# One level of Strassen's scheme in the first layer of seven of eight experts

## The diff under test

In experts 1 to 7 the product of the weights (hidden features x model dimensions) and the tokens (model dimensions x tokens) is taken by blocks of 2 x 2. A unit is now one part j of four (128 features of each half) and one batch c of two (768 tokens). The four blocks of weights are combined by GpSimd into S1 to S4, the four blocks of tokens once into T1 to T4 (T3 takes the place of B12), and seven products of six matmuls each go to four PSUM banks. P1 is copied to SBUF by ScalarE, and VectorE makes the sums u2, u3, c22, c21 and c12; three of the products accumulate on top of what stands in the bank. The first expert keeps the eight products, in the new units. Its order is H0 H1 H2 Y0 Y1 H3 Y2 ..., with a third buffer for the hidden features, and all four quarters of its first unit are placed in the last steps of the MLP. The gate's rounds now stand in VectorE's order within the hidden parts of the third unit. Expert 1 is written out, the loop runs over experts 2 to 7.

```diff
-        HT_E, YT_E = 2 * NCH * EHT, 2 * NCH * CT
-        def expert_plan():
+        UNITS = ((0, 0), (1, 0), (0, 1), (1, 1), (2, 0), (3, 0), (2, 1), (3, 1))
+        NU = len(UNITS)
+        YU = 2 * CT
+        QUARTERS = ((0, 0), (1, 1), (1, 0), (0, 1))
+        def expert_plan(e):
+            if isinstance(e, int) and e == 0:
+                plan = [("H", 0), ("H", 1), ("H", 2), ("Y", 0), ("Y", 1)]
+                for s in range(3, NU):
+                    plan += [("H", s), ("Y", s - 1)]
+                return plan + [("Y", NU - 1)]
             plan = [("H", 0)]
+            for s in range(1, NU):
+                plan += [("H", s), ("Y", s - 1)]
+            return plan + [("Y", NU - 1)]
...
+            def combined(b, slot, c, which, bank, start, done):
+                o = ps[:, bank, 0:HS]
+                xh, xl = x_operand(c, which)
+                for k in range(2):
+                    ah, al = (x[b][:, slot - 1, k, :] for x in (w1h, w1l))
+                    pe.matmul(o, ah, xh[:, k, :], start=(start and k == 0), stop=False, skip_group_check=True)
+                    pe.matmul(o, ah, xl[:, k, :], start=False, stop=False, skip_group_check=True)
+                    last = pe.matmul(o, al, xh[:, k, :], start=False, stop=(k == 1), skip_group_check=True)
+                last.then_inc(done, 1)
+            def expert_hidden(e, s):
+                j, c = UNITS[s]
+                b = j % 2
+                u, v = e * NU + s, (e - 1) * NU + s
+                pe.wait_ge(w1_lo, e * NJ + j + 1)
+                if isinstance(e, int) and s in (0, 2):
+                    pe.wait_ge(t_lo, 3 * c + 3)
+                pe.wait_ge(h_lo, 4 * (u - 1) + 1)
+                combined(b, A11, c, "B11", 0, True, p1_done)
+                pe.wait_ge(h_lo, 4 * (u - 1) + 2)
+                combined(b, S2, c, T2, 1, True, p6_done)
+                pe.wait_ge(h_lo, 4 * (u - 1) + 3)
+                combined(b, S3, c, "T3", 2, True, p7_done)
+                pe.wait_ge(h_lo, 4 * (u - 1) + 4)
+                combined(b, S1, c, T1, 3, True, p5_done)
+                pe.wait_ge(p1_copied, v + 1)
+                combined(b, A12, c, "B21", 0, False, p2_done)
+                pe.wait_ge(u3_done, v + 1)
+                combined(b, A22, c, T4, 2, False, p4_done)
+                pe.wait_ge(c22_done, v + 1)
+                combined(b, S4, c, "B22", 3, False, p3_done)
...
-                    elif f == FT - 3:
-                        pe.wait_ge(x2_lo, DT)
-                        expert_hidden(0, 0, 0)
+                    else:
+                        plain_quarter(0, f + AHEAD - FT)
                     mlp_out(c, f)
...
+            def expert_out(e, s):
+                j, c = UNITS[s]
+                u = e * NU + s
+                b, hb = j % 2, hbuf(e, s)
+                pe.wait_ge(h_lo, 4 * (u + 1))
+                pe.wait_ge(w2_lo, e * NJ + j + 1)
+                for i in range(YU):
+                    at_least(pe, y_added, u * YU + i - 3)
+                    if isinstance(e, int) and e == 0 and s == 0 and i == 0:
+                        pe.wait_ge(sk_step, 1)
+                    o = ps[:, 4 + (s * YU + i) % 4, :]
+                    thalf, t = i // CT, i % CT
+                    for fh in range(2):
+                        lh, ll = (x[hb][:, fh, thalf, t * P:(t + 1) * P] for x in (hh, hl))
+                        pe.matmul(o, lh, w2h[b][:, fh, :], start=(fh == 0), stop=False)
+                        pe.matmul(o, lh, w2l[b][:, fh, :], start=False, stop=False)
+                        last = pe.matmul(o, ll, w2h[b][:, fh, :], start=False, stop=(fh == 1))
+                    last.then_inc(y_done, 1)
+            def first_expert():
+                for kind, s in expert_plan(0):
+                    if kind == "Y":
+                        expert_out(0, s)
+                        continue
+                    for q in range(4):
+                        if s == 1 and q == 2:
                             for gc in range(NCH):
                                 gate_rows(gc)
+                        if s == 2 and q == 0:
+                            gate_fold()
+                        if s > 0:
+                            plain_quarter(s, q)
...
+            def combine(e, s):            # VectorE
+                v = (e - 1) * NU + s
+                b0, b1, b2, b3 = (ps[:, q, 0:HS] for q in range(4))
+                dve.wait_ge(p6_done, v + 1)
+                dve.wait_ge(p1_copied, v + 1)
+                dve.tensor_tensor(u2[:], b1, p1s[:], ALU.add).then_inc(u2_done, 1)
+                dve.wait_ge(p7_done, v + 1)
+                dve.wait_ge(u2_done, v + 1)
+                dve.tensor_tensor(u3[:], b2, u2[:], ALU.add).then_inc(u3_done, 1)
+                dve.wait_ge(p5_done, v + 1)
+                dve.wait_ge(u3_done, v + 1)
+                dve.tensor_tensor(b1, b3, u3[:], ALU.add).then_inc(c22_done, 1)
+                hidden_lo(e, s, 0)
+                dve.wait_ge(p4_done, v + 1)
+                dve.tensor_tensor(b2, b2, u2[:], ALU.add).then_inc(c21_done, 1)
+                hidden_lo(e, s, 1)
+                dve.wait_ge(p3_done, v + 1)
+                dve.tensor_tensor(b3, b3, u2[:], ALU.add).then_inc(c12_done, 1)
+                hidden_lo(e, s, 2)
+                hidden_lo(e, s, 3)
...
+            def first_expert():           # VectorE
+                for kind, s in expert_plan(0):
                     if kind == "H":
-                        if first and s == 1:
+                        if s == 2:
                             gate_start()
-                        for i in range(EHT):
-                            if first and s == 1:
-                                sinkhorn_round(i)
-                            hidden_lo(e, s, i)
-                        if first and s == 1:
-                            for r in range(EHT, SINK):
+                        for q in range(4):
+                            if s == 2:
+                                sinkhorn_round(q)
+                            hidden_lo(0, s, q)
+                        if s == 2:
+                            for r in range(4, SINK):
                                 sinkhorn_round(r)
                     else:
-                        for i in range(CT):
+                        for i in range(YU):
+                            add_output(0, s, i)
...
+                add(slot(S1), slot(A21), slot(A22)).then_inc(w1_sum, 1)     # GpSimd, w1_part
+                sub(slot(S3), slot(A11), slot(A21)).then_inc(w1_sum, 1)
...
+                sub(slot(S2), slot(S1), slot(A11)).then_inc(w1_sum, 1)
...
+                sub(slot(S4), slot(A12), slot(S2)).then_inc(w1_sum, 1)
```

More of the change, by code:

```diff
@@ L39 @@
 EH = EF // 2
-EHT = EH // P
+NJ = EH // P
 NCH = N // HS
@@ L126, in build @@
+        (lrows, wgs), o5 = pack(o_free, ("lrows", [P, NCH, HS], F32), ("wgs", [P, DT, P], F32R))
         w1h, w1l, w2h, w2l = (w1h0, w1h1), (w1l0, w1l1), (w2h0, w2h1), (w2l0, w2l1)
+        hh, hl = (hh0, hh1, hh2), (hl0, hl1, hl2)
+        th, tl = (th0, th1), (tl0, tl1)
+        A21, A22, A11, A12, S1, S2, S3, S4 = range(8)
+        T1, T4, T2 = range(3)
         assert max(o1, o2, o4) <= nc.sbuf_usable_end - base, (o1, o2, o4, nc.sbuf_usable_end - base)
@@ L250, in x_chunk, with hbuf, hbuf_free, w1_free @@
             return flat[:, bass.ds((c // 2) * (DT * S) + (c % 2) * HS + k * S, HS)]
-        HT_E, YT_E = 2 * NCH * EHT, 2 * NCH * CT
-        def expert_plan():
-            plan = [("H", 0)]
[L258 to L262, removed]
+        UNITS = ((0, 0), (1, 0), (0, 1), (1, 1), (2, 0), (3, 0), (2, 1), (3, 1))
[8 more added lines that the diff above has]
+                return plan + [("Y", NU - 1)]
+            plan = [("H", 0)]
+            for s in range(1, NU):
+                plan += [("H", s), ("Y", s - 1)]
+            return plan + [("Y", NU - 1)]
+        def hbuf(e, s):
+            if isinstance(e, int) and e == 0:
+                return s if s < 3 else (s - 3) % 2
+            return (s + 1) % 2
+        def hbuf_free(e, s):
+            if isinstance(e, int) and e == 0:
+                return 0 if s < 3 else (s - 2) * YU if s < 5 else (s - 1) * YU
+            return ((e * NU + s) - 1) * YU
+        def w1_free(e, j):
+            return (e - 1) * NU + 7 + j if j < 2 else e * NU + 1 + j
+        def xblock(xt_, c, k, half):
+            return xt_[:, c, 2 * k:2 * k + 2, half * HS:(half + 1) * HS]
         @block.sync
@@ L326, in _, with load_part @@
                 load_wout(fp)
[L328 to L340, removed]
-            with sp.Fori(1, E) as e:
[L342 to L347, removed]
+            def load_part(e, j):
+                n = e * NJ + j
+                at_least(sp, w1_lo, n)
+                for slot, fh in ((A21, 1), (A11, 0)):
+                    sp.dma_start(raw1[:, slot:slot + 2, :, :].rearrange("p a k f -> p (a k) f"),
+                                 w1[bass.ds(e, 1), :, fh * EH + j * P:fh * EH + (j + 1) * P]
```

(224 more changed lines are left out.)

105 lines of the change are left out of this document (47 added, 58 removed).

## What the kernel has to compute

```python
def _moe2_ref(x, w_gate, w1, w2):          # N=1536, D=512, E=8, F=1024
    logits = x @ w_gate
    logits = logits - logits.max()
    P = np.exp(logits)
    for _ in range(8):
        P /= P.sum(1, keepdims=True) + 1e-09
        P /= P.sum(0, keepdims=True) + 1e-09
        P *= N / E
    out = np.zeros((N, D), dtype=np.float32)
    for e in range(E):
        h = np.maximum(x @ w1[e], 0.0)
        ye = h @ w2[e]
        out += P[:, e:e + 1] * ye
    return out
```

## Baseline

| | |
|---|---|
| median of 3 runs | 1725.14 us |
| lowest, highest | 1721.4, 1726.95 us |
| span of the profiled execution | 1726.4 us |
| TensorE matmul busy | 1637.0 us (95%) |
| VectorE busy | 863.2 us (50%) |
| ScalarE busy | 623.8 us (36%) |
| GpSimd busy | 512.5 us (30%) |

### Its profile

How to read it: one execution, slowest core, us unless ns; L and a number is a source line. 1 busy time by engine, 2 the same in 40 slices (tenths; PEclk the granted TensorE clock), 3 DMA queues, 4 the chain that set the end, 5 groups by cost and what they waited for, 6 DMA issues and landing times.

```text
span 1726.4 us, 25286 instructions
## 1 busy us (share of the span) xinstructions
PE 1637.0 (95%) x8601; PEld 1502.2 (87%) x8601; DVE 863.2 (50%) x1661; ACT 623.8 (36%) x1286; POOL 512.5 (30%) x503
## 2 busy tenths in 40 slices
PE   5888888859999989999999999999999999999998
PEld 5777777759999989999999999999999999999997
DVE  5888888899989985322222222222222222222222
ACT  5878788757888852011111111111111111110110
POOL 4776666580000122333033033033033032031100
PEclk9999999989999999999999999999999999999999
DMA  4232222020000110111011011011010010010001
GB/s 111 81 86 85 79 78 82 24 86 1 1 1 0 49 49 1 50 49 50 0 50 49 0 49 49 0 49 37 12 49 24 24 49 17 31 49 0 0 12 62
DMA packets 50797, 67.82 MB, mean 39 GB/s; under 512 B 16321, under 2 KB 24641, under 8 KB 50753
## 3 DMA queue, kind: packets, MB, share of 16 engines
q1 hardware_dynamic: 50752, 67.25, 12.5%
HBM read 64.09 MB, written 3.15 MB: 39 GB/s over the span
## 4 chain that ended last, share of the span: by engine, by line
PE 80%; DVE 10%; issue 5%; ACT 4%; DVEq 0%; ACTq 0%; POOL 0%; DMA 0%; POOLq 0%
PE ps L471 10%; PE ps L469 10%; PE ps L470 10%; PE ps L570 10%; PE ps L571 10%; PE ps L569 10%; PE ps L484 2%; PE ps L485 2%; PE ps L486 2%; DVE OH L801 2%; PE ps L453 2%; PE ps L454 2%; PE ps L455 2%; PE ps L429 1%; DVE PTl L843 1%
## 5 line engine op out<-in xcount | busy, mean ns | idle before, releaser
L749 ACT ACTIVATE hh<-ps 128x384 fp32r<-128x384 f32 x256 | 125.9, 492 | 917.9 <-PE ps L471 917.9
L471 PE MATMUL ps<-XTh,w1l 128*128 128x384 f32 x1024 | 347.5, 339 | 0.0
L469 PE MATMUL ps<-XTh,w1h 128*128 128x384 f32 x1024 | 347.5, 339 | 0.0
L470 PE MATMUL ps<-XTl,w1h 128*128 128x384 f32 x1024 | 347.3, 339 | 0.0
L969 DVE SCALAR_TENSOR_TENSOR hl<-ps,hh 128x384 fp32r<-128x384 f32 x256 | 142.2, 557 | 394.2 <-ACT hh L749 394.0
L983 DVE SCALAR_TENSOR_TENSOR acc<-ps,gate,acc 128x512 f32<-128x512 f32 x192 | 144.0, 751 | 356.2 <-PE ps L571 356.2
L1094 POOL TENSOR_SCALAR w1h<-raw 128x512 fp32r<-128x512 f32 x64 | 41.0, 641 | 884.5 <-PE ps L571 671.6
L570 PE MATMUL ps<-w2l,hh 128*128 128x512 f32 x768 | 298.8, 389 | 0.0
L571 PE MATMUL ps<-w2h,hl 128*128 128x512 f32 x768 | 298.8, 389 | 0.0
L569 PE MATMUL ps<-w2h,hh 128*128 128x512 f32 x768 | 298.7, 389 | 0.0
L469 PEld LDWEIGHTS ps<-XTh,w1h 128*128 128x128 f32 x1024 | 192.8, 188 | 2.2
(11 more groups left out here) (118 smaller groups left out, 2681.5 us busy)
## 6 DMA issues: line engine op xcount, KB each, us to landing
raw<-in_w SPq DMA_DIRECT2D x32, 1024.0 KB, 5.1
qd<-in_qT SPq DMA_DIRECT2D x32, 192.0 KB, 3.2
kd<-in_kT SPq DMA_DIRECT2D x32, 192.0 KB, 3.2
wst_in<-in_w_in SPq DMA_DIRECT2D x16, 256.0 KB, 2.7
wst_out<-in_w_out SPq DMA_DIRECT2D x16, 256.0 KB, 2.5
qk<-in_qT SPq DMA_DIRECT2D x16, 192.0 KB, 3.1
qk<-in_kT SPq DMA_DIRECT2D x16, 192.0 KB, 3.3
vraw<-in_v SPq DMA_DIRECT2D x16, 192.0 KB, 2.5
```

What stands on the lines that cost most here:

```text
L469: pe.matmul(o, w1h[half][:, k, fs], x_chunk(XTh, c, k), start=(k == 0), stop=False)
L470: pe.matmul(o, w1h[half][:, k, fs], x_chunk(XTl, c, k), start=False, stop=False)
L471: last = pe.matmul(o, w1l[half][:, k, fs], x_chunk(XTh, c, k), start=False, stop=(k == DT - 1))
L749: act.activation(hh[:, s % 2, i, :], ps[:, i, 0:HS], ACT.Relu).then_inc(eh_hi, 1)
```

## A guess before measuring

Prediction: where the change acts the kernel is bound by TensorE, busy all the time at full clock. 1725.1 - 59.3 (matmuls) + 12.5 (first expert) - 5 (end of MLP) = 1673.3 us, stated as 1674 us, range 1664 to 1691 us.

## Timing with the edit

Change in run time: -2.5%.

The changed kernel takes 1680.89 us (median of 4 runs, 1679.25 to 1686.46 us); the kernel before took 1726.05 us (4 runs). The ratio is 0.9754, with a 95% interval from 0.9723 to 0.9785: 45 us less. The profiled execution has a span of 1677.7 us, against 1726.4 us before, so 48.7 us are to be found between the two traces.

The account below looks back on a forecast made before the run.

Parts of the forecast that it names:

- the place of the loss: First expert: the gate's rounds on VectorE would make TensorE wait about 11 us and restart at a low clock, 1.5 us.
- gain at the end of the MLP: End of the MLP: 7.7 us of waits for gl can be filled by three more quarters of expert work, counted as 5 us.
- The count of matmuls: Experts 1 to 7: 336 matmuls stand for 384 in each, 48 x 0.1765 x 7 = 59.3 us removed, all on the path.
- VectorE's sums off the path: Strassen units: VectorE's sums follow the products one by one; the seventh product's bank is ready about 1.3 us early.
- The way to a slower kernel: In 56 units VectorE's sums come late behind earlier outputs, TensorE loses 56 x 1.3 us, about 1746 us; chance of slower 0.04.
- The gate's rounds: First expert: 24.8 us of rounds on VectorE against 13.9 us of TensorE work; about 11 us wait plus 1.5 us restart.

## Looking back

### Why the prediction was right, and where its terms were off

**The main cause.** Seven products in place of eight are 336 matmuls less in a stage where TensorE never waits, and that is worth 58.2 us: with one product given twice, so that there were eight again and all else stayed, an expert took 132.33 us instead of 124.01 us and the kernel 1738.78 us (one run). The whole stage gained 63.8 us (133.12 to 124.01 us an expert, seven experts). The 15.1 us that are missing from the outcome were lost ahead of it: the first expert lost 18.1 us behind its gate, and 3.9 us of scatter between two executions go the other way. The prediction of 1674 us (1664 to 1691) had the sign, the stage and the place of the loss right, and came 7 us under the 1680.89 us. Its gain at the end of the MLP did not come.

**The count of matmuls: 59.3 us forecast, 58.2 us by itself, 63.8 us with what came along.** The forecast took the distance of 0.1765 us that the kernel before shows. From expert 1 on the distance is 0.1745 us on the average in the changed kernel, with seven products and with eight; an expert with eight products in new units takes 0.79 us less than one of the kernel before. These 5.5 us do not come with the count, and not with the new units as such: the first expert of the changed kernel has the new units with eight plain products and still runs most of their matmuls at 0.1767 us. The gain appears with expert 1, where the products of combined blocks begin. What about them brings it was not tried and stays open.

**VectorE's sums off the path: right.** It was forecast that the bank of the seventh product is ready 1.3 us early; the trace shows 1328.50 us against 1329.82 us, 1.32 us, and the same in every unit. TensorE has no wait in any of the 56 units, with VectorE at 59% of the time. The way to a slower kernel that the prediction named (1746 us, by sums that come late) did not occur.

**The gate's rounds: 12.5 us forecast, 18.1 us measured; the term was mis-sized because it held one wait and there are two.** This is the stretch from the end of the gate's fold (the small matmuls that hand the gate's logits to VectorE) to the first matmul of expert 1, at equal work. The forecast was that TensorE waits about 11 us for the rounds and loses 1.5 us at a low clock. It waits 9.6 us for them: output tiles have six matmuls instead of twelve, so four banks hold 5.4 us of work instead of 10.9 us, and VectorE comes to the outputs only behind the rounds. With four of eight rounds left out this wait was gone (one run). What the forecast left out is that GpSimd does nothing for 6.87 us after its last all-reduce, and that the split of the second part of w2 (the second layer's weights) into high and low had been put behind it: TensorE waited another 3.4 us and ran slow matmuls once more. With that split ahead of the all-reduces and nothing else changed, the stretch took 6.3 us less and the kernel 1675.81 us; with four rounds left out as well, the stretch took 17.7 us less than in the changed kernel and the kernel 1661.08 us. So the wait that was forecast at 12.5 us, restart included, cost 11.3 us, and the one that was put at nothing cost 6.3 us. The row was there to be seen in the kernel before, whose GpSimd had the same pause of 6.86 us at the same point, off the path:

```profile
689.20 0.40 POOL L1114 PARTITION_ALL_REDUCE sk<-sk  x1 [2.25 <-DVE sk L957]
696.46 0.61 POOL L1094 TENSOR_SCALAR w1h<-raw 128x512 fp32r<-128x512 f32 x1 [6.86 <-issue]
```

**The end of the MLP: a gain of 5 us forecast, none measured, and the reason was wrong.** The forecast said that TensorE's waits for `gl` (VectorE's low part of the MLP's activations) there, 7.7 us, could be filled by three more quarters (of 12 matmuls each) of the first expert's hidden part. Those waits were not for lack of work: GpSimd was splitting w2 and VectorE's operations took up to 1.65 us instead of 0.55 us. When only that split was moved behind the MLP in the kernel before, VectorE's times went back to 0.55 us, the waits fell from 7.7 to 3.0 us and the kernel took 1716.36 us instead of 1725.99 us. The change moved this split forward too, to before 605 us, and its waits for `gl` are 3.0 us as well. But with all four quarters spent inside the MLP, nothing covers what follows its last matmul: ScalarE's and VectorE's copies of x, the gate's weights and only then the low part that frees the first bank. TensorE waits 4.7 us there and 0.9 us at the fold, waits that the kernel before did not have (read from the trace; no run put the quarters back). That makes 8.6 us of waits instead of 7.7 us, and from the MLP's last chunk to the end of the fold the changed kernel takes 0.9 us more at equal work (113.03 - 6.24 us against 105.90 us):

```profile
642.34 0.34 PE L584 MATMUL ps<-gh,woutl 128*128 128x384 f32 x1
647.34 0.66 PE L522 MATMUL ps<-XTh,w1h 128*128 128x384 f32 x1 [4.66 <-DVE hl L1123]
```

**The sum.** Forecast -59.3 + 12.5 - 5 = -51.8 us; in the traces -63.8 + 18.1 + 0.9 - 3.9 = -48.7 us. The last term is no effect of the change: it arises ahead of the MLP's last chunk of tokens, where both kernels do the same work, and the five traces of the changed kernel and its variants come to that chunk anywhere between 551.29 and 557.24 us (559.58 us in the kernel before, 555.57 us in its variant with the late split). So the first expert lost 5.6 us more than forecast and the end of the MLP gained 5.9 us less, while the stage gained 4.5 us more and 3.9 us were scatter. The closeness of the total is partly luck. One profile for each kernel can't give the total to better than some microseconds; a part of the scatter behind the last chunk is how many matmuls run at half clock after a wait (8 to 28 between 585 and 660 us in these traces). The kernel with four rounds left out is the example: it took 8 us less than expected, though the stretch that the edit concerns was right to 0.4 us.

### What to carry to other kernels

Where one engine is busy without a gap and its work is uniform, a change in the count of its instructions can be priced well from the distance of two starts (59.3 us forecast, 58.2 us measured here); larger errors come from what the change brings along and from the stages around it. When tiles get smaller, count again how many microseconds of work the free banks hold, because a serial piece on another engine that was hidden by the old depth (24.8 us of gate rounds here) may not be hidden by the new one. Before filling a wait with other work, look at why the engine waited for is late: an operation three times its usual length points to another engine, and moving that engine's work can be the cure. And before a difference of a few microseconds is put down to a change, look whether it arises ahead of the first point where the two kernels differ.

### What the runs showed of the hardware

GpSimd pauses 6.8 to 7.1 us between its last all-reduce and its next ordinary operation, in the traces of all seven kernels, whatever that next operation is (a split of w1 or of w2), and with no instruction in the trace. The first all-reduce after a long idle time shows no such pause that its input would not explain (it starts 0.1 us after VectorE's result). The Trainium skill ("GPSIMD Engine Reference", section 2.1, "Instruction dispatch") says that the first call to a freshly loaded GpSimd kernel costs about 6 us of code loading with no visible instruction; the size agrees nearly with the 6.87 us here, but here the pause stands after the custom instruction, before an ordinary one. That code is loaded in it is not shown.

VectorE operations with two operands in SBUF went from 0.55 us to between 0.96 and 1.65 us while GpSimd ran its split, and in one case of the changed kernel to 2.73 us, when GpSimd's operations were longer as well. GpSimd's operations grew too: the 128x512 copy took 0.92 us against VectorE's work and 0.62 us without. The Trainium skill ("SBUF — State Buffer", section "Who interferes with whom") states that a VectorE instruction with two SBUF inputs contends with a GpSimd instruction that reads SBUF, and that one with at most one SBUF input does not, unless it runs in one of VectorE's modes that use both port pairs, which a `tensor_scalar` can enter. The traces agree in all three: VectorE's sums in the Strassen units, which have one operand in PSUM and one in SBUF, kept 0.557 to 0.567 us on the average with GpSimd at 42%, while the MLP's `TENSOR_SCALAR` with its one operand in SBUF went from 0.35 us to 0.77 us during the split in the kernel before.

After the wait of 9.6 us TensorE's matmuls of 512 columns started 0.427 us apart, at a granted clock of 0.50 (1.2 GHz). During the 3.4 us wait that followed the granted clock was 1.00, from 704.3 us on it was 0.50 again, and from 707.9 us on the matmuls started 0.227 us apart (2.4 GHz). After the same wait of 3.0 us for `gl` in the MLP some executions were granted the full clock (1.00 from 607 to 611 us in the changed kernel) and others the half (0.50 from 607.9 to 611.3 us in the kernel before), so the price of a wait of 3 us is not the same in every execution.
